# Log rows by broadcast DMA and ScalarE exponents for the later tiles of a chunked mLSTM, and the norm factor inside the turning product

**Profile.** The page is one execution under the profiler, slowest core; times in us unless marked ns, Lnnn a source line. Parts: engine busy times, 40 slices in busy tenths (PEclk is TensorE's granted clock), DMA queues, the critical chain, the costliest instruction groups (busy, mean ns, idle before and its releaser), DMA issues.

```text
span 506.7 us, 7861 instructions
## 1 busy us (share of the span) xinstructions
PE 472.3 (93%) x3076; PEld 391.1 (77%) x3078; DVE 254.7 (50%) x468; ACT 175.5 (35%) x344; POOL 65.2 (13%) x87
## 2 busy tenths in 40 slices
PE   7685997888999899999999999999999999999996
PEld 4485986786787678888888888888888888888884
DVE  6789886666857465554555456222232222322222
ACT  4654424334233322323544446221231222322222
POOL 3465343232402010000000000000000000000000
PEclk9879798988999899999999999999999999999999
DMA  7283223322201030000032330000010000100001
GB/s 222 87 231 115 82 67 116 111 72 83 67 6 50 1 114 3 0 2 0 20 127 89 103 106 1 0 1 0 1 52 1 0 1 0 48 5 0 2 0 52
DMA packets 14676, 25.81 MB, mean 51 GB/s; under 512 B 1904, under 2 KB 9584, under 8 KB 14640
## 3 DMA queue, kind: packets, MB, share of 16 engines
q1 hardware_dynamic: 14272, 25.14, 16.0%
q10 hardware_dynamic: 368, 0.18, 0.2%
HBM read 23.34 MB, written 1.97 MB: 50 GB/s over the span
## 4 chain that ended last, share of the span: by engine, by line
PE 72%; issue 15%; DVE 8%; POOL 2%; ACT 1%; DMA 1%; SPq 0%; POOLq 0%; DVEq 0%; ACTq 0%
PE gv_bank L1099 44%; PE y_bank L1149 5%; PE y_bank L1151 5%; PE y_bank L1150 5%; PE tail_bank L1158 3%; PE tail_bank L1157 3%; PE att_bank L1035 2%; DVE xn L784 1%; DVE xn L783 1%; PE att_bank L1046 1%; DMA qk_sb<-qk 1%; DVE gv_split L813 1%; PE att_bank L997 1%; POOL rstd L380 1%; PE att_bank L1059 1%
## 5 line engine op out<-in xcount | busy, mean ns | idle before, releaser
L1099 PE MATMUL gv_bank<-x_hi,gv_split 128*128 128x512 f32 (+1 forms) x790 | 246.3, 380 | 2.7 <-DVE hid L837 1.3
L1099 PE MATMUL gv_bank<-x_lo,gv_split 128*128 128x512 f32 (+1 forms) x474 | 177.6, 377 | 0.0
L1099 PEld LDWEIGHTS gv_bank<-x_hi,gv_split 128*128 128x128 f32 x790 | 149.1, 194 | 29.8 <-issue 3.1
L519 ACT ACTIVATE hid_hi<-hid 128x512 fp32r<-128x512 f32 (+1 forms) x79 | 47.1, 596 | 182.3 <-DVE hid L846 91.7
L1099 PEld LDWEIGHTS gv_bank<-x_lo,gv_split 128*128 128x128 f32 x474 | 92.3, 195 | 14.8
L850 DVE TENSOR_TENSOR hid<-hid,gv_bank 128x512 f32<-128x512 f32 x48 | 33.0, 687 | 131.6 <-PE gv_bank L1099 131.6
L512 ACT ACTIVATE hid<-gv_bank 128x512 f32<-128x512 f32 (+1 forms) x79 | 43.9, 556 | 114.2 <-PE gv_bank L1099 114.0
L857 DVE TENSOR_TENSOR hid_lo<-hid,hid_hi 128x512 fp32r<-128x512 f32 (+1 forms) x79 | 54.5, 690 | 46.4 <-ACT hid_hi L519 46.4
L1149 PE MATMUL y_bank<-hid_hi,wo_split 128*128 128x512 f32 (+1 forms) x158 | 60.4, 382 | 0.4 <-DVE hid_lo L857 0.4
L1151 PE MATMUL y_bank<-hid_hi,wo_split 128*128 128x512 f32 (+1 forms) x158 | 59.2, 375 | 0.0
L1150 PE MATMUL y_bank<-hid_lo,wo_split 128*128 128x512 f32 (+1 forms) x158 | 59.2, 374 | 0.0
(11 more groups left out here) (132 smaller groups left out, 415.5 us busy)
## 6 DMA issues: line engine op xcount, KB each, us to landing
gv_raw<-wgv SPq DMA_DIRECT2D x24, 384.0 KB, 3.2
qk_sb<-qk SPq DMA_DIRECT2D x24, 160.0 KB
wo_raw<-wo SPq DMA_DIRECT2D x24, 160.0 KB, 3.1
v_sb<-v SPq DMA_DIRECT2D x12, 168.0 KB, 3.4
gate<-og SPq DMA_DIRECT2D x12, 160.0 KB, 2.3
k_sb<-k SPq DMA_DIRECT2D x10, 160.0 KB, 2.4
outT<-y_out SPq DMA_DIRECT2D x6, 256.0 KB, 2.0
outT<-y_tail SPq DMA_DIRECT2D x3, 128.0 KB, 2.3
```

The lines of the kernel that those rows point to most:

```text
L519: nc.scalar.activation(hid_hi[j][:, 0:size], hid[j][:, 0:size], ACT.Copy).then_inc(hi_done, 1)
L1099: mm = pe.matmul(ps[:, 0:size], lhs, rhs, start=(i == 0), stop=(i == len(passes) - 1))
```

**Timings so far.**

- median of 3 runs: 510.21 us
- profiled execution, its own time: 508.55 us
- span of its profile: 506.7 us
- mean granted clock of TensorE: 0.968
- TensorE busy: 472.3 us, 93%
- VectorE busy: 254.7 us, 50%
- ScalarE busy: 175.5 us, 35%
- GpSimd busy: 65.2 us, 13%
- moved by DMA: 25.81 MB, 51 GB/s

**Reference program.**

```python
for t in range(S):
    m_new = np.maximum(f_gate[:, :, t] + m, i_gate[:, :, t])
    f_stab, i_stab = np.exp(f_gate[:, :, t] + m - m_new), np.exp(i_gate[:, :, t] - m_new)
    C = f_stab[..., None, None] * C + i_stab[..., None, None] * np.einsum('bhd,bhe->bhde', vt, kt)
    n = f_stab[:, :, None] * n + i_stab[:, :, None] * kt
    denom = np.maximum(np.abs(np.einsum('bhd,bhd->bh', n, qt)[:, :, None]), 1.0)
    y[:, :, t] = sigmoid(o_gate) * np.einsum('bhde,bhe->bhd', C, qt) / denom
...
xn = x / np.sqrt(np.mean(x * x, axis=-1, keepdims=True) + 1e-06) * rms_g
g = xn @ w_gate
x = (g * sigmoid(g) * (xn @ w_val)) @ w_out
...
return (sigmoid(x @ w_gate) * (x @ w_val)) @ w_out
```

**Change tried.** For tiles 2 to 11 the log rows are stored to memory once and loaded back with a DMA that gives the same row to all 128 partitions (`logs`); GpSimd adds the mask; ScalarE exponentiates it head by head with the column `a[s]` as its bias, four heads at the end of one unit and four within the next. `a_row` is turned to columns together with the other gate rows. The exponent matmuls of these tiles, and the rounding of logs for them, go. The scores of a tile need no exponentials before them and stand behind the gate products; its state sums and outputs stand at the end of the same unit instead of in the middle of the next one. The turning of the normalised rows to columns was a transpose of `xn`; it is now a matmul of `yg` (rows times gain, from GpSimd) with a diagonal of the norm factors (`by_root`, from ScalarE), so VectorE's `scale_y` goes, and the gain no longer goes into the weights. Early tiles are turned a unit later than before. In the prelude the state sums of tiles 0 and 1 move into unit 0, and tile 1 has its rhs from GpSimd.

```diff
-WEIGH_AT = {1: 2, 3: 3, 5: 4, 8: 5, 11: 6, 14: 7, 17: 8, 20: 9, 23: 10, 26: 11}
-COMBINE_AT = {u + 1: t for u, t in WEIGH_AT.items()}
-TURN_AT = {u + 2: t for u, t in WEIGH_AT.items()}
-
-PREP_AT = dict(zip([0, 1, 2, 3, 4, 8, 10, 12, 14, 15], range(2, NF)))
+SCORE_AT = {1: 2, 3: 3, 6: 4, 9: 5, 12: 6, 15: 7, 18: 8, 21: 9, 24: 10, 27: 11}
+OWN_AT = {u + 1: t for u, t in SCORE_AT.items()}
+TURN_AT = {u + (3 if u < 12 else 2): t for u, t in SCORE_AT.items()}
+EXP_AT = {u - 1: t for u, t in SCORE_AT.items()}
+BEFORE_COLS = B + sum(u < COLS_UNIT for u in TURN_AT)
...
+            def keep_logs(p):
+                c0, c1 = PARTS[p]
+                sp.wait_ge(log_done, p + 1)
+                sp.dma_start(logs_dram[c0:c1].rearrange("c b h s -> (b h) c s"),
+                             log_row[0:B * H, c0:c1]).then_inc(logs_kept[p - 1], 16)
+
+            def load_logs(t):
+                sp.wait_ge(logs_kept[part_of(t) - 1], 16)
+                need(sp, exp_done, 2 * (t - 1) if t >= 2 * B else 0)
+                src = logs_dram[t // B, t % B:t % B + 1].rearrange("b h s -> b (h s)").broadcast_to([P, H * L])
+                sp.dma_start(logs[t % 2][:].rearrange("p h s -> p (h s)"), src).then_inc(logs_in[t % 2], 16)
...
+            keep_logs(1)
+            load_logs(2)
+            load_gv(2)
+            load_wo(2)
+            load_v(2)
+            load_k(2)
+            load_qk(3)
+            load_logs(3)
+            load_gate(2)
...
-            def spread_logs(t):
-
-                c = t // B
-                pool.wait_ge(log_hi_done, part_of(t) + 1)
-                pool.wait_ge(log_lo_done, part_of(t) + 1)
+            def first_spread(t):
+
+                pool.wait_ge(log_lo_done, 1)
                 pool.wait_ge(consts_in, 16)
-                pool.wait_ge(arg_done, 2 * (t - 1))
                 at = C_SEL + H * (t % B)
                 nc.gpsimd.tensor_tensor(
-                    rhs[t % 2][0:ROWS], log_rows[:, c].unsqueeze(1).broadcast_to([ROWS, H, L]),
-                    consts[0:ROWS, at:at + H].unsqueeze(2).broadcast_to([ROWS, H, L]), ALU.mult).then_inc(rhs_done, 1)
+                    rhs[t][0:ROWS], log_rows[:].unsqueeze(1).broadcast_to([ROWS, H, L]),
+                    consts[0:ROWS, at:at + H].unsqueeze(2).broadcast_to([ROWS, H, L]), ALU.mult).then_inc(rhs_pool, 1)
+
+            def ban_logs(t):
+
+                pool.wait_ge(logs_in[t % 2], 16 * (t // 2))
+                nc.gpsimd.tensor_tensor(logs[t % 2][:], logs[t % 2][:], banned.unsqueeze(1).broadcast_to([P, H, L]),
+                                        ALU.add).then_inc(logs_banned, 1)
+
+            def gain_y(t):
+
+                pool.wait_ge(y_done, t + 1)
+                if t == 0:
+                    pool.wait_ge(gains_in, 16)
+                need(pool, xt_done, t)
+                nc.gpsimd.tensor_tensor(yg[:, 0:DM], y[t % 2][:, 0:DM], gain_row[:], ALU.mult).then_inc(yg_done, 1)
+
+            def gain_tail(t):
+
+                nc.gpsimd.tensor_tensor(yg[:, DM:3 * P], y[t % 2][:, 2 * P:DM], gain_row[:, 2 * P:DM],
+                                        ALU.mult).then_inc(yg_done, 1)
...
-            def exponential(t):
-
-                act.wait_ge(arg_done, 2 * t + 2)
-                act.wait_ge(att_out, t - 1)
-                nc.scalar.activation(prob[t % 2][:].rearrange("p h s -> p (h s)"), inter_ps, ACT.Exp).then_inc(exp_done, 2)
+            def exponential(t, g):
+
+                if g == 0:
+                    act.wait_ge(logs_banned, t - B + 1)
+                    act.wait_ge(cols_done, part_of(t) + 1)
+                    act.wait_ge(att_out, t - 1)
+                for h in range(HG * g, HG * g + HG):
+                    ins = nc.scalar.activation(prob[t % 2][:, h], logs[t % 2][:, h], ACT.Exp, bias=a_col[:, t, h:h + 1])
+                ins.then_inc(exp_done, 1)
...
+                nc.scalar.activation(squares[:], y[t % 2][:], ACT.Square, scale=MEAN_ROOT,
+                                     accum_out=ssq[:]).then_inc(ssq_done, 1)
+
+            def turn_root(t):
+
+                act.wait_ge(rstd_done, t + 1)
+                need(act, xt_done, t)
+                nc.scalar.activation(by_root[:], ident, ACT.Copy, scale=rstd[:]).then_inc(root_done, 1)
...
-                if n < NF:
-                    if n == 0:
-                        act.wait_ge(gain_done, 1)
-                    nc.scalar.activation(wgv[f][:, :, 0], raw[:, :, 0], ACT.Copy, scale=gain_col[:, 0:1])
-                    nc.scalar.activation(wgv[f][:, :, 1], raw[:, :, 1], ACT.Copy, scale=gain_col[:, 1:2])
-                else:
-                    nc.scalar.activation(wgv[f][:, :, 0:2], raw[:, :, 0:2], ACT.Copy)
+                nc.scalar.activation(wgv[f][:, :, 0:2], raw[:, :, 0:2], ACT.Copy)
...
                 activate(u)
-                if u in WEIGH_AT:
-                    exponential(WEIGH_AT[u])
+                if u in SCORE_AT:
+                    exponential(SCORE_AT[u], 1)
                 round_hidden(u)
+                if u in OWN_AT:
+                    sum_squares(OWN_AT[u])
                 gv, out = weight_steps(u)
                 for n in gv:
                     round_gv(n)
                 for n in out:
                     round_wo(n)
-                if u in WEIGH_AT:
-                    gate_tanh(WEIGH_AT[u])
-                if u == 2:
-                    round_logs(2)
-                    round_a(2)
+                if u in OWN_AT:
+                    turn_root(OWN_AT[u])
+                if u in EXP_AT:
+                    exponential(EXP_AT[u], 0)
+                if u in SCORE_AT:
+                    gate_tanh(SCORE_AT[u])
                 if u == 3:
                     gate_exponentials(2)
-                if u in COMBINE_AT:
-                    sum_squares(COMBINE_AT[u])
                 if u in TURN_AT:
...
-            def scale_y(t):
-
-                dve.wait_ge(rstd_done, t + 1)
-                need(dve, xt_done, t)
-                nc.vector.tensor_scalar(xn[:, 0:DM], y[t % 2][:, 0:DM], rstd[:], DM_ROOT, ALU.mult, ALU.mult)
-                nc.vector.tensor_scalar(xn[:, DM:3 * P], y[t % 2][:, 2 * P:DM], rstd[:], DM_ROOT, ALU.mult,
-                                        ALU.mult).then_inc(xn_done, 1)
...
-                if n < NF:
-                    for m in range(2):
-                        nc.vector.scalar_tensor_tensor(
-                            out=wgv[f][:, :, 2 + m], in0=raw[:, :, m], scalar=gain_col[:, m:m + 1],
-                            in1=wgv[f][:, :, m].bitcast(F32), op0=ALU.mult, op1=ALU.subtract)
-                    nc.vector.scalar_tensor_tensor(
-                        out=wgv[f][:, :, 4], in0=raw[:, :, 2], scalar=gain_col[:, 2:3], in1=w_tail[:],
-                        op0=ALU.mult, op1=ALU.subtract).then_inc(gv_ready, 1)
-                    return
...
-            def later_exponents(t):
-
-                pe.wait_ge(rhs_done, t - B + 1)
-                if t == B:
-                    pe.wait_ge(lhs_rest, 1)
-                pe.wait_ge(a_lo_done, part_of(t) + 1)
-                pe.wait_ge(state_done, updated(t - 1))
-                if t == B:
-                    pe.wait_ge(y1_done, B)
-                else:
-                    pe.wait_ge(comb_done, t - B)
...
-                    pe.wait_ge(exp_done, 2 * t + 2)
+                    pe.wait_ge(state_done, 1 if t == B else updated(t - 1))
+                if t == B:
+                    pe.wait_ge(y1_done, B)
+                if t > B:
+                    pe.wait_ge(comb_done, t - B)
...
-                    mm = pe.transpose(xt_ps(t)[:, P * m:P * m + P], xn[:, P * m:P * m + P], ident)
+                    mm = pe.matmul(xt_ps(t)[:, P * m:P * m + P], yg[:, P * m:P * m + P], by_root[:], start=True, stop=True)
...
             turn_x(0)
-            state_sums(0)
             keep_clock_up(WARM_TURN, y_bank[:, 1])
             turn_x(1)
-            state_sums(1)
             for u in range(UNITS):
                 gate_products(u)
-                if u in WEIGH_AT:
-                    later_exponents(WEIGH_AT[u])
-                if u in COMBINE_AT:
-                    t = COMBINE_AT[u]
+                if u == 0:
+                    state_sums(0)
+                    turn_gates(1)
+                if u in SCORE_AT:
+                    scores(SCORE_AT[u])
+                value_products(u)
+                if u == 0:
+                    state_sums(1)
+                if u == COLS_UNIT:
+                    turn_gates(2)
+                if u > 0:
+                    result_products(u - 1)
+                if u in SCORE_AT:
+                    t = SCORE_AT[u]
                     if t < NT - B:
                         state_sums(t)
                     own_outputs(t, 0)
                     own_outputs(t, 1)
                     state_outputs(t).then_inc(att_out, 1)
-                value_products(u)
-                if u in WEIGH_AT:
-                    scores(WEIGH_AT[u])
```

(95 more changed lines are left out.)

202 lines of the change are left out of this document (91 added, 111 removed).

**Effect.** The kernel now needs 1.1% more time.

The changed kernel takes 515.78 us (median of 5 runs, 515.28 to 520.12) where the kernel before took 511.44 us beside it (5 runs, 509.7 to 512.26). The ratio is 1.0111, 95% interval 1.0064 to 1.0158: slower by 1.1%, where 487 us and a faster kernel were forecast. The profiled execution of the changed kernel, 520.12 us with a span of 518.3, is the slowest of its five, so its distance to the profile of before (11.6 us of span) is more than the median shows.

The account below looks back on a forecast made before the run. TensorE, busy for 93% of the span, was taken as the bound. 7.3 us of matmuls plus 16 us of waits (70% of 22.8) made 23 us, so 510 becomes 487 us, between 479 and 499.

Parts of the forecast that it names:

- 22.8 us of waits are in reach, 70% of them count.: Attention part: TensorE's waits for normalised rows, before scores and for weighted values total 22.8 us; 70%, 16 us, counted as gained.
- 7.3 us of matmuls go, and the turning product stays three matmuls of the same size.: TensorE, attention part: all 40 exponent matmuls go, saving 7.3 us; turning rows to columns costs the same as before.
- Unit 0 can begin 3.5 us earlier.: End of prelude: state sums of the first two tiles move behind the first gate product, starting unit 0 some 3.5 us earlier.
- Eight short exponentials a tile, 2 to 2.5 us, on an engine with room.: ScalarE, each tile: eight short exponentials replace one of 1.02 us, estimated at 2 to 2.5 us; busy 16.2 of 34 us.
- The log rows come late, in one queue behind a store and ahead of the weights: DMA queue: late log loads hold ScalarE and TensorE 3 us in each of ten tiles, giving 517 us; chance of slower 0.07.

**Why the prediction was wrong.**

The forecast was 487 us, a gain of 23 us; measured was a loss of 1.1%, 511.44 to 515.78 us.

The main cause is the order of work that came with the change. A kernel with the changed arithmetic and other places for six steps took 497.4 us, 2.9% less than the kernel before (95% interval 2.3 to 3.6), where the change as it stands took 1.1% more. The largest gain of a single step is that of a tile's outputs: they now stand at the end of the unit that has its scores. Put back behind the gate products of the next unit, and nothing else altered, the kernel took 509.88 us (ratio to the kernel before 0.9967 instead of 1.0111, 7.4 us). Next is the turning of tile 2, which came to stand behind the columns of the last gate part, in one PSUM bank with them: ahead of them again, 511.03 us (5.5 us less than the changed kernel). Each of these differences is good to about 3 us, so which of the two is larger is open. The other four (the store of logs ahead of weight loads in one DMA queue, the norm factor ahead of ScalarE's next activation, the last gate logs a unit later, tile 1's spreading on GpSimd) gave 4.6, 3.8, 3.4 and 2.7 us when altered alone, the last of them not clear of the uncertainty. Two of the six, the store and the norm factor, are new places and no return to the order before; and since no kernel has the new arithmetic in the old order, it isn't shown how the 2.9% divides between the arithmetic and the order.

Point by point:

- "22.8 us of waits are in reach, 70% of them count." This is the step that failed. Two of the three kinds of waits that were named did go: 10.8 us for the normalised rows and 8.5 us ahead of the scores. But others of the same size came, since TensorE's order was altered in the same change: 6.5 us for the gated half of a unit, 5.0 us for the columns, 2.7 us for the gate exponentials. And the third kind, 3.5 us for the weighted values, became one wait of 5.8 us. The forecast took waits away and asked of none of the moved steps what it would now wait for. In the kernel before, a tile's exponentials were done ahead of its scores. Now half of them come behind the activation of the same unit, VectorE's weighing behind those, and TensorE comes to the outputs after the value and result products alone; with the outputs in the next unit a set of gate products lies between as well.
- The granted clock was left out of the sum. From the activation of unit 0 to that of unit 6 it was 0.70 of full speed against 0.84 before, and these units took 52.7 us against 41.8, though TensorE was idle for only 7.5 us more (14.7 against 7.2); the other 3.4 us are busy time of TensorE, which also holds the state sums that moved in. Behind a wait of 5.8 us TensorE's matmuls of 256 columns followed each other every 0.21 us instead of every 0.12, at 1.2 instead of 2.4 GHz, so a wait cost more than its own length. With the outputs alone put back, the profile had 4.3 us less idle time in units 6 to 29 and 8.5 us less of their time, at a granted clock of 0.98 instead of 0.95 (one of its faster executions beside the slowest of the changed kernel, so the 8.5 us are somewhat too much).
- "7.3 us of matmuls go, and the turning product stays three matmuls of the same size." The exponent matmuls went. The turning did not stay: a product of float32 rows with a diagonal shows as six matmuls of 0.94 us together where three transposes took 0.55 us, both at full clock. Over 12 tiles that is 4.7 us, so 2.6 of the 7.3 us are left. In units 6 to 29 TensorE's busy time even rose, from 150.9 to 152.8 us, though one tile's scores and one turning more fall into that stretch. Going back to transposes, with ScalarE scaling the rows, didn't help: 520.1 us. ScalarE's step became longer (0.62 instead of 0.40 us) and stood ahead of the activations, and TensorE's waits for the gated half grew from 6.5 to 9.8 us; that this hid the gain is likely and not shown. How much of the 4.7 us is time of the kernel was not settled.
- "Unit 0 can begin 3.5 us earlier." It began at 26.88 us instead of 26.29. From the turning of tile 0 to unit 0 it took 5.3 instead of 7.1 us, so moving the state sums gave about 1.8 of the 3.5 us. But tile 0's rows were ready 3.3 us later (18.32 against 15.07 us). Of these, 0.9 us is that the gate rows came later from memory in this profile, and 1.5 us is that the spreading for tile 1 on GpSimd ran beside two small VectorE operations, which took 2.13 us instead of 0.60. With the spreading back on VectorE the unit began at 25.13 us, which again holds 0.75 us of earlier gate rows. With all six edits it did begin early, at 22.80 us against 26.29 in the kernel before.
- "Eight short exponentials a tile, 2 to 2.5 us, on an engine with room." Right in size: two groups of 1.26 us a tile. ScalarE has room on average, but each of its steps stands in one queue with the next unit's activation.
- "The log rows come late, in one queue behind a store and ahead of the weights", the way to the other side, at 3 us in each tile. It happened once and not in each tile: the DMA queue stood from 36.5 to 54.2 us, until the running sum was done, and ScalarE then waited 6.4 us for weights. With the store behind those loads the kernel took 512.56 us, 4.6 us less. That the time came out near the 517 us of this way is chance: it was added up from ten waits of 3 us that didn't happen.

**What to carry to other kernels.**

When a change removes work or waits and also moves steps in the fixed order of the bottleneck engine, price each moved step by what has to be ready when the engine now comes to it, and by what stands ahead of that in the other engines' queues. Check above all the units that are short and the ones that set up something once, for there a wait of 5.8 us was followed here by a stretch at half clock. When the result is a small loss, alter one place at a time, and then all together, before giving up the change: here six places hid a gain of 2.9%.

**What the runs showed of the hardware.**

A float32 product that turned 128 columns was two matmuls (0.94 us for three products), a float32 transpose of the same tile one (0.55 us for three), although the source has three instructions in each case.

A two-input operation of VectorE was stretched while GpSimd ran a long two-input one. Two of 32x128 took 0.60 us in the kernel before, and 2.13 us beside the spreading in each of the seven kernels run with it on GpSimd. With the spreading on VectorE they took 0.60 us once and 1.28 us once, there beside a copy on GpSimd. The masking of 128x1024 that the change gave to GpSimd did the same to the low parts of a unit's hidden block, an operation that took 0.42 us in unit 4, at 69.26 us:

```profile
80.25 2.40 POOL L395 TENSOR_TENSOR logs<-logs,consts 128x1024 f32<-128x1024 f32 x1
...
80.64 2.29 DVE L887 TENSOR_TENSOR hid_lo<-hid,hid_hi 128x256 fp32r<-128x256 f32 x1 [0.48 <-ACT hid_hi L575]
```

VectorE's operation ends 0.28 us after GpSimd's (82.93 against 82.65 us). The Trainium skill, in GPSIMD Engine Reference, Key points, says that GpSimd shares its SBUF interfaces with VectorE and contends with VectorE's instructions that have two SBUF inputs; by that statement the trace agrees, 2.29 us against 0.42. What these longer VectorE operations cost the kernel was not tested: every changed kernel has the masking on GpSimd.
